# Row tiles for the router's logits: one in each chunk of the attention stage instead of three in each of the last, the product one chunk behind the turning, and weight pieces moved as four transfers each

### Which function is being tuned?

```
k_n = k / (norm(k) + 1e-6)                     # B, H, S, D = 4, 8, 768, 48
for t in range(S):
    y[t] = q[t] @ state
    state = state + beta[t] * outer(k_n[t], v[t] - k_n[t] @ state)
x = y as rows                                  # N = 3072 rows of DM = 384

logits = x @ w_gate                            # E = 8 experts
e = argmax(logits);  gate = softmax(logits)[e]
x = gate * (relu(x @ w1[e]) @ w2[e])           # F = 1024

h = x @ w_in                                   # FF = 2048
out = (h * sigmoid(h)) @ w_out
```

### What does the change do?

Chunk c now turns row tile c - 2 and multiplies row tile c - 3, from chunks 2 and 3 on; after chunk 23 two tiles are turned and three multiplied. The turning and the logits share one bank of their own, bank 5: columns 0 to 383 for the turned tile, the other 128 for the logits of HL = 16 tiles. So ScalarE copies the logits of the first 16 tiles to `L` on the way, and VectorE the last 8. `L` gets memory of its own. SyncE loads row tile c - 2 at the start of its part of chunk c, and row tiles have 3 places instead of 6. Each piece of the weights is loaded by four transfers instead of one, each of a quarter of the columns, and stored likewise.

```diff
-    NX = 6
+    NS = 4
+    NX = 3
+    HL = (512 - DM) // E
...
-        all_parts = lambda b: 16 * len(range(b, NP, NST))
-        begun = [0]
-        for c in range(NC):
-            begun.append(min(begun[-1] + 3, max(c - 2, 0)) if c >= NC - LEAD else 0)
-        logit_tiles = lambda c: range(begun[c], begun[c + 1])
+        all_parts = lambda b: 16 * NS * len(range(b, NP, NST))
+        logit_cols = lambda k_: slice(DM + k_ % HL * E, DM + (k_ % HL + 1) * E)
-        logit_bank, turn_bank = bank[0], bank[1]
+        turn_bank = bank[5]
...
     def load_stage(i):                        # SyncE
-                e_, layer, span = w_piece(i)
-                sp.dma_start(stage[:, i % NST], (w1, w2)[layer][e_, :, span]).then_inc(stage_load[i % NST], 16)
+                e_, layer, begin = w_piece(i)
+                for s_ in range(NS):
+                    at = slice(s_ * PC // NS, (s_ + 1) * PC // NS)
+                    sp.dma_start(stage[:, i % NST, at], (w1, w2)[layer][e_, :, begin + at.start:begin + at.stop]).then_inc(stage_load[i % NST], 16)
     def store_parts(i):
-                sp.dma_start(w16_v[e_, layer][:, :, span], parts[:, i % NST]).then_inc(parts_store[i % NST], 16)
+                for s_ in range(NS):
+                    at = slice(s_ * PC // NS, (s_ + 1) * PC // NS)
+                    sp.dma_start(w16_v[e_, layer][:, :, begin + at.start:begin + at.stop], parts[:, i % NST, :, at]).then_inc(parts_store[i % NST], 16)
...
             for c in range(NC):               # SyncE
+                if c >= 2:
+                    load_rows(c - 2)
...
-                while rows_loaded < min(begun[min(c + 2, NC)], max(c - 1, 0)):
-                    load_rows(rows_loaded)
-                    rows_loaded += 1
...
             for c in range(NC):               # TensorE, after the state's update
-                for k_ in logit_tiles(c):
-                    turn_rows(k_)
-                    logits(k_)
+                if c >= 3:
+                    logits(c - 3)
+                if c >= 2:
+                    turn_rows(c - 2)
             outputs(NC - 1)
-            for k_ in range(begun[NC], NT):
+            for k_ in range(NT - 2, NT):
+                logits(k_ - 1)
                 turn_rows(k_)
-                logits(k_)
+            logits(NT - 1)
...
             def copy_rows(k_):                # ScalarE
                 act.wait_ge(x_turned, k_ + 1)
+                if k_ == HL:
+                    act.copy(L[:, 0:HL].rearrange("p n e -> p (n e)"), turn_bank[:, DM:DM + HL * E]).then_inc(l_copied, 1)
...
-                for k_ in logit_tiles(c):
-                    copy_rows(k_)
+                if c >= 2:
+                    copy_rows(c - 2)
...
-            dve.tensor_copy(L[:], logit_bank[:, 0:NT * E].rearrange("p (n e) -> p n e", n=NT)).then_inc(l_copied, 1)
-            dve.wait_ge(l_copied, 1)
+            dve.tensor_copy(L[:, HL:].rearrange("p n e -> p (n e)"), turn_bank[:, DM:DM + (NT - HL) * E]).then_inc(l_copied, 1)
+            dve.wait_ge(l_copied, 2)
```

More of the change, by code:

```diff
@@ L65, in build @@
         slot_new = sb("slot_new", [P, SLOTS], I32)
+        L = sb("L", [P, NT, E])
         ident = sb("ident", [P, P])
@@ L104, in build @@
             sbm = lambda name, shape, dt=F32: moe.enter_context(nc.sbuf_tensor(name, shape, dt))
-            L = sbm("L", [P, NT, E])
             top = sbm("top", [P, NT])
@@ L227, in w_piece @@
             e_, layer, cut = i // 4, i // 2 % 2, i % 2
-            return e_, layer, slice(cut * PC, cut * PC + PC)
+            return e_, layer, cut * PC
         def ff_piece(i):
@@ L293, in _ @@
             sp.dma_start(wg[:], w_gate).then_inc(wg_load, 16)
-            rows_loaded = 0
             for c in range(NC):
+                if c >= 2:
+                    load_rows(c - 2)
                 if 1 <= c and c - 1 + NQ < NC:
@@ L307, in _ @@
             store_y(NC - 1)
-            for k_ in range(rows_loaded, NT):
-                load_rows(k_)
+            load_rows(NT - 2)
+            load_rows(NT - 1)
             def load_weights(j, layer):
@@ L409, in turn_rows @@
                     pe.wait_ge(xt_copied, k_)
[L410 to L413, removed]
                 for kd in range(KD):
@@ L419, in logits @@
                 pe.wait_ge(xt_copied, k_ + 1)
+                if k_ == HL:
+                    pe.wait_ge(l_copied, 1)
+                if k_ == 0:
+                    pe.wait_ge(wg_load, 16)
                 for kd in range(KD):
-                    m = pe.matmul(logit_bank[:, k_ * E:(k_ + 1) * E], XT[:, k_ % 2, kd * P:(kd + 1) * P], wg[:, kd], start=kd == 0, stop=kd == KD - 1)
+                    m = pe.matmul(turn_bank[:, logit_cols(k_)], XT[:, k_ % 2, kd * P:(kd + 1) * P], wg[:, kd], start=kd == 0, stop=kd == KD - 1)
                 m.then_inc(logits_mm, 1)
@@ L574, in convert @@
                 span = slice(h * HPC, (h + 1) * HPC)
-                act.wait_ge(stage_load[i % NST], 16 * (i // NST + 1))
+                act.wait_ge(stage_load[i % NST], 16 * NS * (i // NST + 1))
                 if i >= NST:
-                    act.wait_ge(parts_store[i % NST], 16 * (i // NST))
+                    act.wait_ge(parts_store[i % NST], 16 * NS * (i // NST))
                 act.mul(parts[:, i % NST, 0, span], stage[:, i % NST, span], SW).then_inc(w_hi, 1)
@@ L612, in _ @@
                     convert(i, 1)
-                for k_ in logit_tiles(c):
-                    copy_rows(k_)
+                if c >= 2:
+                    copy_rows(c - 2)
             take_y(NC - 1)
-            for k_ in range(begun[NC], NT):
-                copy_rows(k_)
+            copy_rows(NT - 2)
+            copy_rows(NT - 1)
             def load_piece(i):
@@ L640, in _ @@
                 act.wait_ge(parts_store[i], all_parts(i))
-            act.wait_ge(l_copied, 1)
+            act.wait_ge(l_copied, 2)
             load_piece(0)
```

### Where does the old version spend its time?

The page is one execution under the profiler, slowest core; times in us unless marked ns, Lnnn a source line. Parts: engine busy times, 40 slices in busy tenths (PEclk is TensorE's granted clock), DMA queues, the critical chain, the costliest instruction groups (busy, mean ns, idle before and its releaser), DMA issues.

```text
span 1159.8 us, 32477 instructions
## 1 busy us (share of the span) xinstructions
PE 933.3 (80%) x14557; PEld 663.7 (57%) x14557; DVE 489.4 (42%) x999; ACT 318.6 (27%) x559; POOL 61.7 (5%) x76
## 2 busy tenths in 40 slices
PE   4366665666777752999999999498999999999998
PEld 4366655655656642777777878243545546454464
DVE  4986767677453124322232222265335160522500
ACT  1212221322232310322322322154234150422400
POOL 1000000000000001000100100301010100000000
PEclk9965555555565565999999999698999999999999
DMA  9466866656544636386886670300010100000000
GB/s 253 135 203 178 249 181 205 191 189 198 188 152 152 199 126 251 139 315 228 300 308 259 257 259 28 84 5 28 11 45 4 46 7 21 8 13 16 1 28 28
DMA packets 68042, 159.10 MB, mean 137 GB/s; under 512 B 32368, under 2 KB 42608, under 8 KB 63424
## 3 DMA queue, kind: packets, MB, share of 16 engines
q1 hardware_dynamic: 58912, 133.83, 34.6%
q0 software_dynamic: 3520, 10.82, 3.4%
q10 hardware_dynamic: 5472, 12.39, 3.0%
HBM read 163.49 MB, written 40.70 MB: 176 GB/s over the span
## 4 chain that ended last, share of the span: by engine, by line
PE 71%; issue 9%; DVE 8%; ACT 6%; DMA 4%; SPq 1%; POOL 1%; ACTq 0%; DVEq 0%
PE bank L516 14%; PE s_bank L529 11%; PE s_bank L493 10%; PE bank L482 7%; PE bank L529 5%; PE bank L353 3%; PE s_bank L387 3%; PE bank L376 3%; PE bank L402 3%; PE bank L365 3%; PE bank L421 3%; PE bank L398 3%; DMA W<-w_parts 2%; ACT S_sb L565 1%; PE bank L415 1%
## 5 line engine op out<-in xcount | busy, mean ns | idle before, releaser
L516 PE MATMUL bank<-xT,WI 128*128 128x512 f16 x864 | 197.0, 392 | 8.5 <-DVE xT L966 8.5
L516 PEld LDWEIGHTS bank<-xT,WI 128*128 128x128 f16 x864 | 86.4, 101 | 117.7 <-issue 12.7
L493 PE MATMUL s_bank<-W,hT 128*128 128x384 f16 x744 | 126.0, 326 | 10.6 <-DVE hT L951 9.4
L482 PE MATMUL bank<-xsT,W 128*128 128x128 f16 x2232 | 131.4, 220 | 1.7 <-issue 1.2
L482 PEld LDWEIGHTS bank<-xsT,W 128*128 128x128 f16 x2232 | 128.6, 99 | 3.2 <-issue 1.8
L529 PE MATMUL s_bank<-WO,gT 128*128 128x384 f16 x768 | 126.3, 326 | 0.0
L529 PEld LDWEIGHTS s_bank<-WO,gT 128*128 128x128 f16 x768 | 75.1, 98 | 50.0
L493 PEld LDWEIGHTS s_bank<-W,hT 128*128 128x128 f16 x744 | 71.2, 98 | 56.2 <-issue 10.6
L977 DVE TENSOR_TENSOR gT<-g,gT 128x512 f16<-128x512 f32 x96 | 66.4, 692 | 65.7 <-ACT gT L684 65.7
L684 ACT CAST gT<-g 128x512 f16<-128x512 f32 x96 | 59.3, 618 | 81.2 <-DVE g L975 81.2
L975 DVE TENSOR_TENSOR g<-bank,sig 128x512 f32<-128x512 f32 x96 | 65.6, 683 | 21.0 <-ACT sig L680 21.0
(11 more groups left out here) (125 smaller groups left out, 966.4 us busy)
## 6 DMA issues: line engine op xcount, KB each, us to landing
W<-w_parts SPq DMA_DIRECT2D x62, 1536.0 KB
stage<-in_w SPq DMA_DIRECT2D x32, 768.0 KB, 7.1
w_parts<-parts SPq DMA_DIRECT2D x32, 768.0 KB, 5.1
KQ<-in_kq SPq DMA_DIRECT2D x48, 192.0 KB, 5.9
KV<-in_kv SPq DMA_DIRECT2D x24, 384.0 KB, 7.8
y_sorted<-ys ACTq DMA_DIRECT2D x31, 192.0 KB, 4.2
x_rows<-Y_sb SPq DMA_DIRECT2D x96, 48.0 KB, 2.1
x_homes<-x_rows SPq DMA_DIRECT2D x24, 192.0 KB, 2.8
```

What stands on the lines that cost most here:

```text
L482: m = pe.matmul(b[:, f_ * P:(f_ + 1) * P], w1h(j % NW, pw)[:, kd, fi * P:(fi + 1) * P], xsT[:, j % 2, px, kd * P:(kd + 1) * P], start=(kd ...
L493: m = pe.matmul(b[:, 0:DM], hT[:, j % 2, ph, fi * P:(fi + 1) * P], w2h(j % NW, pw)[:, fi, :], start=(fi == 0 and t == 0), stop=(fi == KF - ...
L516: m = pe.matmul(bank[2 + t % 3][:], wi(pw)[:, kd, fi * P:(fi + 1) * P], xT[:, n % 2, px, kd], start=(kd == 0 and i == 0), stop=(kd == KD - ...
```

### How long did it take before?

| What | Value |
|---|---|
| median of three runs | 1167.59 us |
| the profiled execution | 1161.61 us, span 1159.8 us |
| TensorE busy (matmul) | 933.3 us, 80% of the span |
| VectorE, ScalarE busy | 489.4 us, 318.6 us |
| mean granted TensorE clock | 0.823 |
| state product (L365) starts, chunk 1, 16, 17, 23 | 57.4, 274.1, 295.2, 404.4 us |
| first expert product on the chain (L482) | 459.2 us |
| `stage<-in_w`, issue to landing | 768 KB, 7.1 us |
| `w_parts<-parts`, issue to landing | 768 KB, 5.1 us |

### Did it help?

New time over old: 0.9543, so faster.

The kernel with the change takes 1113.01 us (median of 4 runs, 1111.44 to 1120.22), the kernel before beside it 1168.01 us: ratio 0.9543, 95% interval 0.95 to 0.9587.

A forecast was written before the change was run, and what follows sets the result against it. The prediction took the recurrence on TensorE to set the time of a chunk, 14.4 us in chunks 1 to 16. Terms of +18, -40 and -3 us made -25, and -5 for the split led to 1138 us, range 1115 to 1160.

The forecast's parts named there:

- the split: Weight transfers split in four: shorter packets let TensorE's instructions through a little sooner, -5 us, a guess of either sign.
- the schedule: New placing of row tiles in the chunks and after the recurrence: +18, -40 and -3 us, together -25 us.
- the late chunks: Chunks 16 to 22: one product and one turning replace three alternating row tiles, 5.8 us less each, -40 us.
- the early chunks: Chunks 2 to 15: one product and turning added, partly hidden by the state copy, 1.3 us each, +18 us.
- The tail: After the recurrence: two row tiles remain instead of three, -3 us.
- The feared side: Chunks 2 to 22: TensorE waits 3 us each for row tiles behind weight transfers, +63 us, about 1205; slower given 0.09.

### Why was the prediction wrong?

**Outcome.** Faster was forecast and came, but 55 us (1168.0 to 1113.0) where about 30 were forecast (1138, range 1115 to 1160). The main cause is the new schedule of the row tiles: with weight pieces whole it measured 1129.8 us beside 1166.1, so 36.4 us. The second is the split of each weight piece into four transfers, alone 23.8 us (1142.3 beside 1166.1), and 18.6 us on top of the schedule. The direction and the late chunks were right. Two terms of the sum were mis-sized: the split, a guess of -5 us "of either sign", by 13.6 us, and the schedule, -25 us, by 11.4, most of it in the early chunks. Below, a stretch of chunks runs from VectorE's residual in the first to that in the last, and "issue" idle is TensorE's in chunks 1 to 16 where nothing else is said.

**The late chunks: right.** The forecast was that one product and one turning with no copy between them take the place of three alternating tiles, -40 us over chunks 16 to 22. Measured: -37.3 us with the schedule alone, -40.3 with all of the change, in chunks 16 to 23. That the product comes a chunk later is a good part of the whole gain: with it in the same chunk as the turning, TensorE waited 26.7 us for ScalarE's copy and the kernel took 1135.0 us, 22 more. One tile in each chunk without that delay was worth only 7.4 us beside three in each of the last (1135.0 and 1142.3, both with the split).

**The early chunks: mis-sized.** I forecast +18 us, 1.3 us in each of 14 chunks. With the schedule alone chunks 1 to 16 got 6.8 us longer. Products and turnings added 17.6 + 11.7 = 29.3 us of TensorE's work and removed 12.6 us of waiting for the copied state, near what was reckoned. But TensorE's busy time rose by 15.3 us only: the rows of its six recurrence groups sum to 150.5 us before and 141.1 in this run, at a granted clock of 0.62 instead of 0.53, and the rest is more overlap of the added work with its neighbours. The forecast priced the added work and put both at nothing. "Issue" idle added 4.2 us. With all of the change chunks 1 to 16 got 9.1 us shorter, as "issue" idle fell by 14.4 us instead. The Trainium skill, "TensorE: Matmul & The Clock Gate", section "Part 1: The HAM clock gate", says that the throttled clock is the default and activity releases it; the traces of the two kernels agree in direction (busy share 0.65 and clock 0.53 before, 0.75 and 0.70 after), but with every fourth partition a busy share of 0.75 went with a clock of 0.61. That the new layout raises the clock isn't shown: over the whole kernel the four executions with the change had 0.847 to 0.871, the profiled one the highest, and yet one at 0.851 was faster (1111.4 us beside 1113.6).

**The split: far too small.** The forecast took TensorE's "issue" idle for something unexplained, quoted one of its lines (26.4 us at the solve) and gave its change -5 us. It was 61.4 us in chunks 1 to 16 over all lines, and it comes at every 127 or 128 matmuls, or a multiple, when TensorE needs the next page of 16.4 KB of instructions by DMA. In all runs together 425 of 427 such stops in chunks 1 to 23 end 1.0 to 1.8 us after a page has landed. The page's packet started 2.28 us after the page before on average in the kernel before, and 1.68 us with the change. Taking the weight traffic out of the recurrence cut the idle to 42.8 us; the split alone cut it to 45.9 us. That is the mechanism that was guessed, "lets its instructions through a little sooner", but for the wrong reason: shorter packets. Short rows in a single load left the idle at 62.5 us and the kernel at 1131.7 us, as with whole pieces; long rows in four transfers, each of every fourth partition, brought the idle to 42.5 us. So four transfers over all partitions let instruction pages pass sooner, and short rows aren't what does it. The four loads of a piece also leave SyncE over about 2 to 3.5 us where a single one takes 0.5, so the traffic comes more spread; no run separates that from the size of a portion. The Trainium skill, "DMA: Bandwidth & Descriptors", section "Queues, rings and completion order", says that each DMA engine goes round between the queues that have work and drains a whole packet of several descriptors before it switches; that smaller portions are quicker to pass would fit that, but the four transfers of neighbouring partitions (idle 60.7 us, 1139.1 us) and the two of half the columns (60.0 us, 1117.6 us) don't follow from it alone. Why four over all partitions shorten the waits and these don't stays open.

**The rest of the split's gain is only partly told.** Alone, it gained 7.5 us in chunks 16 to 23 too, 5.1 of them as less TensorE busy time (94.3 to 89.2 us, clock 0.54 to 0.58). Why isn't shown. Two transfers in place of four took 1117.6 us with page waits still at 60.0 us. Over chunks 1 to 23 four transfers save 27.5 us of "issue" idle beside whole pieces and two save 8.5, but four bring 11.0 us of waits for row tiles and two bring 2.1, so that little of the difference is left.

**The tail: wrong sign.** The forecast was -3 us, for one row tile fewer after the last chunk. Measured +1.5 us after the residual of chunk 23. Most of it was lost ahead of the tiles. From that residual to the end of the outputs' copy it took 7.9 us before and 10.9 after, with TensorE's granted clock at 0.86 and at 0.50. From the copy to the end it took 745.9 us before, 744.4 with the change and 743.6 with whole pieces, so the tile fewer did bring 1.4 to 2.3 us. Of the rest, SyncE took a part: chunk 23's outputs were copied at 367.46 us, but it was issuing eight stores of weight quarters until 370.6:

```profile
365.43 5.16 SPq L265 DMA_DIRECT2D w_parts<-parts  x8
...
366.98 0.48 ACT L572 COPY Y_sb<-bank 128x384 f32<-128x384 f32 x1 [2.42 <-PE bank L401]
370.64 2.54 SPq L272 DMA_DIRECT2D x_rows<-Y_sb  x4
373.28 1.70 SPq L278 DMA_DIRECT2D x_homes<-x_rows  x2
```

In the kernel before, the same copy ended at 413.92 and the store began at 415.37; with whole pieces it began at once. With the split alone, where the three tiles also remain, this stretch was 6.4 us longer than before.

**The feared side: small.** The strongest way to be slower was that TensorE, in order, would wait 3 us in each of 21 chunks for a row tile queued behind the weight transfers, +63 us. Those waits are 3.0 + 8.0 = 11.0 us in chunks 1 to 23, and none with whole weight pieces.

### What carries over to other kernels?

When a tuned kernel shows TensorE idle by "issue", count the matmuls between the stops: if the counts are constant (here 127 or 128, or a multiple) and match the instruction queue's packets, TensorE waits for instruction pages, and all its lines are to be added up before a change to the DMA traffic is priced. Not all of it goes with the traffic: with the weight transfers taken out, and 95 GB/s of the 198 left, 42.8 of 61.4 us remained. Bulk transfers that need not hurry can be tried in a few portions over all partitions, as long as the issuing engine has nothing urgent behind them (eight store issues took SyncE 5.16 us where two took 1.61). Side work that alternates between two engines is best spread one unit to each round and run one round behind.

### What did the runs show of the hardware that was not expected?

- Instruction pages cost TensorE 61.4 us of 215.8 while 198 GB/s of other traffic ran, 42.8 of 185.0 at 95 GB/s, and 2.3 of 115.4 at 53 GB/s, where a page lasted 6.1 us instead of the 4.2 us of the second case.
- The packet of a page took 1.1 to 1.2 us on average in every run; what the traffic changed was its start, 1.18 us after the page before with the DMA engines under 30% busy and 2.90 us with them over 80% busy (medians in the kernel before, 5 and 23 pages).
- Four transfers of 32 neighbouring partitions took 41.3% of the DMA engines' span; four of every fourth partition, with rows and bytes the same, 36.0% of a shorter one, and the kernel 18 us less.
- Cutting rows from 6144 to 1536 bytes (loads) and 3072 to 768 (stores) raised q1's packets from 58912 to 96288 and its time only from 35.3% to 36.9% of the span.
- The granted clock of chunks 1 to 16 lay between 0.53 and 0.70 in the ten traces. The mean solve matmul took 276 ns at 0.53 and 253 ns at 0.70, but 244 ns at 0.64, so the clock over a stretch doesn't give the time of one line in it.
